# An extra one-row gather on GpSimd ahead of the first expert's gathers, in a fused attention and mixture-of-experts kernel

## The edit

A GpSimd memset clears a new one-column index tile, `row_zero`, at the start, and the count of set-up steps grows by one. After its waits for the stores, and ahead of its wait for the token list, GpSimd issues one more indirect DMA: 128 copies of row 0 of `x_rows` into `x_tok[:, 0, :]`, and it waits until they have landed. The first expert's first gather overwrites that tile.

```diff
+        self.warmed = sem("warmed")
         self.at = [0, 0]
+        self.row_zero = sb("row_zero", [P, 1], U32)
...
-    SET = 12 + FINE_ROUNDS
+    SET = 13 + FINE_ROUNDS
...
             pool.memset(ap[:], value).then_inc(self.ready, 1)
+        pool.memset(self.row_zero[:], 0).then_inc(self.ready, 1)
...
                 for r in range(2):
                     pool.wait_ge(stored[r], 16 * UNITS // 2)
+                pool.indirect_dma_start(
+                    out=x_tok[:, 0, :], out_offset=None, in_=x_rows,
+                    in_offset=bass.IndirectOffsetOnAxis(ap=quick.row_zero[:, 0:1], axis=0)).then_inc(quick.warmed, 16)
+                pool.wait_ge(quick.warmed, 16)
                 pool.wait_ge(quick.listed, 1)
                 for t in range(T3):
                     pool.indirect_dma_start(
```

## The program it belongs to

```python
# attention: B, H, S, D = 4, 8, 768, 48
for t in range(S):
    state = alpha[:, :, t, :, None] * state + einsum('bhd,bhe->bhde', k[:, :, t], v[:, :, t])
    y[:, :, t] = einsum('bhd,bhde->bhe', q[:, :, t], state)
x = y.transpose(0, 2, 1, 3).reshape(3072, 384)

# experts: N, D, E, F = 3072, 384, 8, 1024; cap = N // E = 384 tokens for each expert
logits = x @ w_gate
for idx in argsort(-logits.flatten()):          # largest first
    tok, e = idx // E, idx % E
    if assigned[tok] >= 0 or counts[e] >= cap:
        continue
    assigned[tok] = e; counts[e] += 1
for e in range(E):
    out[assigned == e] = maximum(x[assigned == e] @ w1[e], 0.0) @ w2[e]

# gated layer: d_ff = 1536
g = out @ w_gate2
result = (g * (1 / (1 + exp(-g))) * (out @ w_val)) @ w_out
```

## Where the time went without the edit

| what | value |
|---|---|
| median time of three runs | 854.0 us |
| the profiled execution's own time | 853.57 us |
| span of the profile | 851.7 us |
| TensorE busy | 821.5 us, 96% of the span |
| VectorE busy | 508.2 us, 60% |
| ScalarE busy | 299.1 us, 35% |
| GpSimd busy | 235.7 us, 28% |
| mean granted TensorE clock | 0.982 of full speed |
| TensorE busy, 117.00 to 152.50 us (end of attention and first phase) | 20.17 of 35.50 us |
| TensorE busy, 152.50 to 160.00 us (gathers and transposes) | 6.89 of 7.50 us |
| TensorE busy, 166.00 to 240.00 us (first expert and later) | 73.82 of 74.00 us |

### Profiler output for the unedited kernel

One profiled execution on the slowest core, in us unless ns is written; L12 is line 12 of the kernel. 1 busy time (PEld: TensorE's weight loads), 2 busy tenths in 40 slices (PEclk: granted clock), 3 DMA queues, 4 the chain that ended last, 5 costly groups with the idle time before them and its releaser, 6 DMA issues.

```text
span 851.7 us, 16768 instructions
## 1 busy us (share of the span) xinstructions
PE 821.5 (96%) x6116; PEld 784.0 (92%) x6116; DVE 508.2 (60%) x1095; ACT 299.1 (35%) x607; POOL 235.7 (28%) x263
## 2 busy tenths in 40 slices
PE   9999993899999999999999999999999999999995
PEld 5888882699999999999999999999999999999995
DVE  9999987746554655465546554655466546642332
ACT  2566652432343234322432333233323332333221
POOL 3222210388613041304130413041305040504001
PEclk9999996899999999999999999999999999999998
DMA  8898852402300230023002300230023002300000
GB/s 292 280 328 286 288 174 77 147 1 75 103 27 1 74 102 20 8 74 102 18 9 74 102 18 9 74 102 18 9 74 102 18 9 74 102 19 11 0 1 32
DMA packets 25858, 70.98 MB, mean 83 GB/s; under 512 B 3808, under 2 KB 10464, under 8 KB 25824
## 3 DMA queue, kind: packets, MB, share of 16 engines
q1 hardware_dynamic: 19296, 56.39, 20.2%
q0 software_dynamic: 3072, 9.44, 3.4%
q10 hardware_dynamic: 3456, 4.72, 1.5%
HBM read 61.10 MB, written 9.44 MB: 83 GB/s over the span
## 4 chain that ended last, share of the span: by engine, by line
PE 80%; DVE 2%; ACT 1%; issue 1%; POOLq 0%; POOL 0%; DVEq 0%; ACTq 0%
PE ps_up L1775 48%; PE ps_acc L1775 28%; PE ps_up L1868 1%; PE ps_turn_again L1002 1%; PE ps_turn_again L1023 1%; PE ps_turn L1781 1%; DVE z_low L1720 1%; ACT z_high L1654 0%; PE ps_turn_again L840 0%; DVE quick_at_row L922 0%; DVE quick_at_row L809 0%; PE ps_up L1781 0%; POOLq L1908 0%; DVE x_low L1761 0%; DVE quick_base L822 0%
## 5 line engine op out<-in xcount | busy, mean ns | idle before, releaser
L1775 PE MATMUL ps_up<-z_high,gated_high 128*128 128x384 f32 x576 | 197.8, 343 | 1.5 <-DVE z_low L1720 1.5
L1775 PE MATMUL ps_up<-z_high,gated_low 128*128 128x384 f32 x576 | 195.0, 339 | 0.0
L1775 PE MATMUL ps_up<-z_low,gated_high 128*128 128x384 f32 x576 | 192.9, 335 | 0.0
L1560 POOL TENSOR_TENSOR w_low<-w_raw,w_high 128x384 fp32r<-128x384 f32 x120 | 118.5, 1013 | 251.3 <-ACT w_high L1641 251.0
L1775 PEld LDWEIGHTS ps_up<-z_high,gated_high 128*128 128x128 f32 x576 | 108.2, 188 | 3.0 <-issue 2.1
L1725 DVE TENSOR_TENSOR act_out<-ps_up,act_out 128x384 f32<-128x384 f32 x96 | 53.4, 556 | 92.4 <-ACT act_out L1657 90.7
L1775 PEld LDWEIGHTS ps_up<-z_high,gated_low 128*128 128x128 f32 x576 | 108.3, 188 | 0.0
L1775 PEld LDWEIGHTS ps_up<-z_low,gated_high 128*128 128x128 f32 x576 | 108.1, 188 | 0.0
L1660 ACT CAST u_high<-ps_up 128x384 fp32r<-128x384 f32 x96 | 46.0, 479 | 169.6 <-DVE ps_up L1729 169.6
L1657 ACT ACTIVATE act_out<-ps_up 128x384 f32<-128x384 f32 x96 | 47.1, 490 | 144.8 <-PE ps_up L1775 144.8
L1775 PE MATMUL ps_acc<-gated_high,u_high 128*128 128x384 f32 x288 | 97.3, 338 | 0.3 <-DVE u_low L1732 0.3
(11 more groups left out here) (220 smaller groups left out, 1420.3 us busy)
## 6 DMA issues: line engine op xcount, KB each, us to landing
w_raw<-in_experts SPq DMA_DIRECT2D x64, 384.0 KB, 3.0
qka_in<-in_qka SPq DMA_DIRECT2D x22, 770.5 KB, 5.7
gated_raw<-in_gated SPq DMA_DIRECT2D x12, 576.0 KB, 6.2
v_in<-in_v SPq DMA_DIRECT2D x24, 192.0 KB, 5.2
x_rows<-y_rows ACTq DMA_DIRECT2D x24, 192.0 KB, 4.4
qka_in<-in_qka SPq DMA_DIRECT2D x2, 512.0 KB, 4.7
qka_in<-in_qka SPq DMA_DIRECT2D x2, 258.5 KB, 3.4
out<-o_tok,to_rows POOLq DMA_INDIRECT x24
```

The source lines that it names most:

```text
L1560: part = pool.tensor_tensor(w.low[:, m % RING, cols], w.raw[:, m % RING, cols], w.high[:, m % RING, cols].bitcast(F32), ALU.subtract)
L1775: mm = pe.matmul(acc, lhs[a], rhs[b], start=(first and i == 0), stop=(last and i == 2))
```

## Forecast, written ahead of the run

The prediction took the chain through 20 fixed warm-up matmuls and a gapless TensorE to set the end; 1.2 us sooner on GpSimd left 0 to 0.1 us at the first product, hence 853.9 us, range 853.2 to 854.7 us.

## Measured

Run time stayed within half a per cent, down by 0.48%.

The changed kernel takes 849.49 us (median of six runs, 849.20 to 850.92) where the kernel before takes 853.76 us (six runs, 853.37 to 854.21). The ratio is 0.9952, with a 95% interval of 0.9942 to 0.9963. The forecast was 853.9 us. Between the two kernels 4.3 us have to be found, in the profiles as well (spans of 851.7 and 847.4 us).

What follows compares the result with a forecast made beforehand.

Steps and rivals of the forecast that it cites:

- the sum for the time behind the first expert's first product: Expert work after the first product: TensorE has no gap (73.82 of 74.00 us busy) where an earlier weight load could help.
- The step on the way from the token list to the first product: Token list to first product: 20 fixed warm-up matmuls hold the first two tiles' transposes; product 0 to 0.1 us sooner.
- The third tile's: Third token tile's transpose on TensorE: waits 0.49 us for its DMA, would come 0.5 us sooner without moving the product.
- The step on GpSimd: First expert's gathers: first loses about 0.95 us, second about 0.2 us, third lands about 1.2 us sooner.
- first-use cost: GpSimd's first gathers: excess over the second expert's 0.99 us is paid at first use, so an idle-time gather absorbs it.
- The fear of a slower routing phase: Routing's first phase: the extra gather's descriptor writing and 128 reads hold up VectorE and TensorE, giving 856.0 us; slower by over 0.2%: 0.05.

## Looking back

### Why the prediction was wrong

The main cause, which the prediction doesn't have at all: the change allocates an index tile of 4 bytes a partition, and this moves the low half of the gated weights and all z and u parts (the gated layer's input and its hidden part, each kept as a high and a low part) by 32 bytes in SBUF against the weights' high half. With that tile alone, unused and with no gather, the kernel took 849.7 us; with the gather alone, its index read from a tile that was there already, it took 853.85 us against 853.89 us before, and the changed kernel takes 849.49 us. TensorE's matmuls of the gated layer, 2592 in all, follow each other a little faster, though not in every pairing: z_high with the weights' low half starts the next one after 173.5 ns on average and not 177.2 ns, z_high with the high half after 179.0 and not 181.5 ns, while z_low with the high half stays within 0.5 ns (173.6 and 173.1 ns). An expert's gated layer is about 0.5 us shorter, and over eight experts that makes 3.9 of the 4.3 us.

The step that failed is the sum for the time behind the first expert's first product. The prediction said that later TensorE has no gap in which an earlier weight load could help (73.82 of 74.00 us busy), and counted the new tile only as a memset of 0.1 us in the set-up. The readings are true (the memset took 0.09 us), and TensorE stayed as busy. But busy time was taken as fixed time, and the tile's effect on the addresses of others was put at nothing without a reason. The matmuls of the gated layer fill 457.8 us of the kernel before; in the changed one the same matmuls fill 454.0 us. The range of 853.2 to 854.7 us and the chance of 0.03 for faster both followed from leaving that out.

The step on the way from the token list to the first product was nearly right in its conclusion, and in part for another reason. The prediction had the first product move by 0 to 0.1 us, because the transposes of the first two token tiles come behind 20 warm-up matmuls and would stay where they are, and the low parts on VectorE follow them. The product is at 160.48 us and was at 160.50 us; counted from the token list it came after 8.86 us and not 9.10 us (8.87 us with the gather alone, 9.04 to 9.29 us in the six kernels without it). The first transposes didn't stay: they began 0.35 us earlier, as the warm-ups were over sooner. The third tile's, forecast 0.5 us sooner, came 0.13 us sooner. That didn't move the product because VectorE itself was busy with weights and routing until 159.07 us; the low parts began at 159.11 us. The gather alone brought no measurable time (ratio 0.9998, 0.9989 to 1.0008).

The step on GpSimd was wrong in its reason and its size. The prediction took the first gather's excess (1.94 us against 0.99 us in the second expert) for a first-use cost, and forecast that the third gather would land 1.2 us sooner. The added gather, now the first of the kernel, took 1.17 us, so first use costs at most some 0.2 us in length. The three gathers after it took 0.96, 1.51 and 1.44 us instead of 1.94, 1.22 and 0.95 us, and the third ended only 0.16 us sooner, 0.38 us counted from the token list. In both kernels VectorE splits weights meanwhile, before and after:

```profile
152.48 3.56 DVE L1749 TENSOR_TENSOR w_low<-w_raw,w_high 128x768 fp32r<-128x768 f32 x4
```

```profile
152.70 3.56 DVE L1756 TENSOR_TENSOR w_low<-w_raw,w_high 128x768 fp32r<-128x768 f32 x4
```

Before, this began just ahead of the first gather (152.54 us), after, just behind it (152.58 us). The gathers of 1.2 us and more all overlap this stretch; the one of 0.95 us before, at 156.31 us, came after it, and the one of 0.96 us after had begun 0.12 us ahead of it. That fits waits of GpSimd for VectorE that moved from the first gather to the next two; no run took VectorE's work away, so the reason is argued and not shown. The Trainium skill says, in "SBUF — State Buffer" under "Who interferes with whom", that only the port pair shared by VectorE and GpSimd makes one wait for the other, but also that `tensor_tensor`, the operation of these subtractions, didn't stall DMA in a probe. The longer gathers beside VectorE would fit the first and not the second, and no run here decides.

The fear of a slower routing phase didn't come true: the added gather was issued at 133.80 us and had landed after 4.5 us, some 13 us before the list. The list was done 0.22 us later than before, but only 0.05 us later with the gather alone, and 0.58 us later with the tile alone, so that isn't the gather's doing.

What stays open is which reads of TensorE meet, and what rule the distances follow. The runs show that the distances between the operands count and not a common move (all operands moved together by 32 bytes: 853.7 us), that 32 bytes more between the high half and z and u are not enough (z, u and the expert weights moved, but not the low half: 852.5 us against 853.5 us before), and that the effect isn't a matter of the remainder by 64 bytes (a 96-byte tile: 853.2 against 853.5 us). Other engines and DMA aren't needed for it. Before the change z_high with the low half is slow also in the 40 matmuls during which neither ScalarE, VectorE nor GpSimd was at work and no DMA packet under way: 178.1 ns on average, and 173.8 ns in the 34 such matmuls of the changed kernel. So the slow pace arises within TensorE's own work.

### What to carry to other kernels

Before a small gain or loss is put down to what a change does, run its allocation alone: a tile of a few bytes moves every tile behind it, and here that was worth 4.2 us, while the added gather alone changed nothing that could be told from noise. Where TensorE is busy nearly all the time, look at the mean length of equal matmuls by operand pair before and after; a padding between the tiles that its matmuls read costs one line to try. A spread between forms of one shape (343, 339 and 335 ns before) is a hint at most: the fastest kernel still has 340, 334 and 334 ns. No rule for the right padding came out of these runs: 32 bytes gave 0.5%, 64 bytes cost 0.1%, 96 bytes gave 0.1% or nothing.

### What the runs showed of the hardware

The pace of back-to-back fp32 matmuls of 128x128 on 384 columns depends, in this kernel, on how far the tiles that they read lie from each other in SBUF: 173.4 to 178.0 ns from start to start for z_high with the low half, over five layouts. The forms trade places between layouts: with a 64-byte tile z_low with the high half took 177.8 ns and was 173.1 ns before. The Trainium skill says in "TensorE: Matmul & The Clock Gate", under "Step-by-step: what each phase is for", that the weights of the next tile are read through a port of their own and take no read bandwidth from the running matmul. The runs agree only roughly: the loads run beside the matmuls (TensorE is busy for 73.82 of 74.00 us and its loads for 72.20 us of the same stretch), but 2 to 3% of the pace hang on the distances between tiles, and here the measurement decides. Whether it is a load and a running matmul that meet isn't shown.

The time at which TensorE's clock rose differed from kernel to kernel, and not by the gather. The 20 warm-up matmuls before and after:

```profile
151.22 6.97 PE L1868 MATMUL ps_up<-quick_idt 128*128 128x512 bf16 x20
```

```profile
151.44 6.39 PE L1875 MATMUL ps_up<-quick_idt 128*128 128x512 bf16 x20
```

The windows of the changed kernel:

```profile
153.00:155.00 2.00, 2.00 (x6) 0.76 (x5) 2.00 (x3) 0.88 (x2) 1.70 (x2) 0.50 0.32 84
155.00:157.00 2.00, 2.00 (x10) 0.84 (x8) 1.90 (x6) 0.00 (x0) 1.70 (x2) 0.91 0.41 111
```

The column before the last two is the granted clock, at 0.50 the 1.2 GHz level and at 1.00 the 2.4 GHz level. Before, it was 0.50 and 0.68 in these two windows, so the clock rose some 0.9 us earlier in the changed kernel. But without the added gather it was 0.50 and 0.94 with the 96-byte tile, 0.72 and 1.00 with the 64-byte tile, and 0.50 and 0.56 with the tile alone, each in one profile.

An early rise isn't a gain by itself. With the 64-byte tile the warm-ups ended first of all, at 157.25 us, TensorE then waited for the second and third gather, and the clock fell again as the first products began:

```profile
157.00:159.00 2.00, 1.12 (x8) 0.57 (x6) 1.79 (x7) 0.55 (x2) 0.51 (x1) 1.00 0.62 177
159.00:161.00 2.00, 0.76 (x4) 0.56 (x5) 1.78 (x6) 1.34 (x5) 0.00 (x0) 0.99 0.13 35
161.00:164.40 3.40, 3.40 (x12) 3.40 (x12) 0.03 (x2) 1.44 (x2) 0.00 (x0) 0.50 0.91 296
```

TensorE was busy for 1.12 and 0.76 of 2.00 us, and then ran 3.4 us at a granted clock of 0.50, with matmuls of 0.52 us instead of 0.34. That makes up most of the delay of this execution, whose first gated layer began at 187.93 us, where the kernel before had it at 186.14 us.
